# Splits of weights and token sums divided into sum, high part and low part, placed apart in the bilinear stage

## The chip, the core and the metric

The kernel runs on one core of a Trainium2 chip. The metric is the device time of the program in microseconds (us). Five engines work side by side, each through its own instructions in order: TensorE (PE, matmuls; PEld, its weight loads), VectorE (DVE), ScalarE (ACT), GpSimd (POOL) and SyncE (SP, which issues transfers). They wait for each other by semaphores. An engine that waits does nothing else.

## What is computed

Three layers follow each other: a linear recurrence over 768 steps (attention with a state), a mixture of eight experts, and a gated layer. The edits touch only the last one and what prepares it:

```python
def _moe2_ref(x, w_a, w_b, w_out) -> np.ndarray:
    a = x @ w_a
    b = x @ w_b
    return (a * b @ w_out).astype(np.float32)
```

Here x is 1536 tokens by 384, `w_a` and `w_b` are 384 by 1536 and `w_out` is 1536 by 384, all float32.

## The kernel before

**Splits.** A product with float32 operands is made of three passes of a faster matmul type. For that each operand x is split into a high part h (x rounded to that type) and a low part l = x - h, and the passes are h·h, l·h and h·l. A split is two instructions: ScalarE writes h (an ACTIVATE with Copy), VectorE waits for it and writes l (a TENSOR_TENSOR that subtracts). The helper `split` (L1013) issues both, one after the other. In the rows `wch`, `woh`, `xch` and `gh` are high parts, `wcl`, `wol`, `xcl` and `gl` low parts, of weights a and b, of `w_out`, of token columns and of the gated result.

**The bilinear stage.** The 1536 tokens are three tiles t of 512; the 1536 inner features are twelve blocks f of 128. The stage walks 36 items k = (r, t, f): three rounds r of four blocks f each, and in a round the three token tiles (`items`, L1466). Items 0 to 3 (`plain_mm`, L1507) compute a and b for 512 tokens directly, in 18 matmuls of 512 columns. From item 4 on (`gates_open` L1495, `gates` L1539) a bilinear scheme computes the same with 11 block products of 256 columns in three passes, 33 matmuls. It needs, beside the raw pieces (*singles*), sums and differences of weight pieces (`weights_sum`, L1351, three adds on VectorE into `wsum`, two buffers in turn) and of token columns (`columns_sum`, L1294, into `xsum`). These sums are split as well: 640 elements per partition for the weights of a block, 512 for each of five column pairs of a tile, of which three (0, 3, 4) are sums. Each item also has 12 matmuls of 384 columns for the product with `w_out` (`outs`, L1605), one item late.

**What an item does after its products.** ScalarE copies the first accumulators to `cross` (L1505, in plain items L1528). In a plain item VectorE then multiplies (`left`, L1537). From item 4 on it makes `shared` (L1565, L1567) and `left` (L1569, L1573, L1575) in five instructions; L1569 frees the accumulators that the next item's products overwrite, and L1575 ends the item's gate. Then ScalarE writes `gh` (L1582) and VectorE `gl` (L1587), at the start of the next item in program order. At the end of a round's four blocks, `leave` (L1628) evicts four accumulators, by ScalarE in round 0 (L1636) and by VectorE after.

**What sets the order.** Each engine's queue follows the order of the code. In item k come `gates_high(k-1)` and `gates_low(k-1)`, then the first products, then `ahead(k)` (L1655), then the rest of the gate. `ahead` prepares operands for later items, and what it puts on VectorE stands in front of the item's own `shared` and `left`. It is written out by hand for items 0 to 8; `later` (L1693) spreads the blocks of rounds 1 and 2 over items 8 to 14 and 20 to 26. Raw weights come two blocks at a time into two buffers (`load_group`, L1262); SyncE issues the next load when `m_w` and `m_wo` of a group's last block are done (`group_read`, L1375). Weight operands have five slots: the high half of block f waits until the last product of block f - 5 is through (`m_free_w`, `m_free_o`).

Of the kernel before, what the change touches and what calls it, by code (L numbers as in the profile page):

```python
# [24 lines left out]
ALU = mybir.AluOpType  # L25
# [43 lines left out]
def build(nc, dims, qk, v, vt, a, w_gate, w1, w2, wa, wb, wo, out, CAP):  # L69
# [37 lines left out]
    with ctx:  # L107
# [1149 lines left out]
        m_plain_h, m_plain_l, m_plain_w, m_plain, m_sum_read = ({} for _ in range(5))  # L1257
        NPL = 4
# [102 lines left out]
        def weights_low(f):  # L1361

            h_, l_ = lazy["wch"][:, f % NWS], lazy["wcl"][:, f % NWS]
# [45 lines left out]
        def begin_bilinear():  # L1409

            for f in range(GF):
                weights_begin(f)
                weights_single(f)
                split_o(f)
# [35 lines left out]
        with bl:  # L1450
# [204 lines left out]
            def ahead(k):  # L1655

                if k == 0:
                    weights_begin(2)
                    weights_single(2)
                    split_o(2)  # L1660
                    tag_rows()
                elif k == 1:
                    weights_begin(3)
                    weights_single(3)
                    split_o(3)
# [154 lines left out]
```

## Time and profile before

| what | value |
|---|---|
| median of 3 runs | 592.76 us (592.35 to 614.44) |
| the profiled execution | 591.82 us, its span 590.6 us |
| TensorE busy | 535.4 us (91%) |
| VectorE busy | 474.2 us (80%) |
| ScalarE busy | 312.0 us (53%) |
| bilinear stage | about 344 to 585 us of the span |

The profile is of one execution. Busy times are sums over an engine's instructions, and matmuls overlap in it: one is shown longer than the distance from its start to the next one's, so a TensorE that is shown busy is not at its peak. What the stage loses is read from start to start, and from the waits. The granted clock is TensorE's; 1.00 is 2.4 GHz and 0.50 is 1.2 GHz.

### The profile page before, as it was taken

The page shows a single profiled execution, that of the slowest core. Times are in us where ns is not written, and L with a number is a line of the kernel's source. Part 1 is how long each engine was busy: PE and PEld are TensorE (multiplying, and loading weights), DVE is VectorE, ACT ScalarE, POOL GpSimd, SP SyncE. Part 2 cuts the span into 40 slices and gives each one's busy share as a digit, 9 for nine tenths or more (in the row PEclk, how much of TensorE's full clock was granted, in tenths as well). Part 3 has the DMA queues.
Part 4 walks back from the last instruction along what each step waited for, and adds up shares of the span by engine and source line. Part 5 has one row for each costly group of instructions (what it writes and reads, how often), then busy time and mean ns, then how long its engine had stood idle before and what let it go on. Part 6 is the DMA issues. An engine that isn't in the chain of part 4 may idle for free.

```text
span 590.6 us, 11367 instructions
## 1 busy us (share of the span) xinstructions
PE 535.4 (91%) x4223; PEld 499.2 (85%) x4224; DVE 474.2 (80%) x1104; ACT 312.0 (53%) x725; POOL 48.7 (8%) x62
## 2 busy tenths in 40 slices
PE   1559996899999989999999999688999999989996
PEld 1327763799999989999999987687998999989995
DVE  5999999888798897777887767677788668887574
ACT  5656665846565677777787854424344323422211
POOL 1000000001121130000000005300000000002022
PEclk9867897999999989999999999899999999999999
DMA  8998033498231257656665472200022000001011
GB/s 317 290 384 308 15 160 79 168 282 225 71 93 51 71 160 256 245 201 202 220 232 201 158 82 82 80 1 1 0 82 82 1 1 2 0 1 41 14 55 53
DMA packets 46327, 73.36 MB, mean 124 GB/s; under 512 B 16520, under 2 KB 38792, under 8 KB 45384
## 3 DMA queue, kind: packets, MB, share of 16 engines
q1 hardware_dynamic: 44360, 67.97, 36.0%
q0 software_dynamic: 1920, 4.75, 2.5%
q8 instruction: 31, 0.51, 0.4%
q14 instruction: 16, 0.13, 0.1%
HBM read 55.76 MB, written 16.97 MB: 123 GB/s over the span
## 4 chain that ended last, share of the span: by engine, by line
PE 57%; DVE 28%; ACT 10%; issue 3%; DMA 1%; POOL 1%; SPq 0%; DVEq 0%; POOLq 0%
PE psum L1138 11%; PE psum L1194 11%; PE psum L1479 9%; PE psum L1598 5%; PE psum L912 4%; PE psum L713 4%; PE psum L863 3%; PE psum L914 3%; DVE left L1569 2%; ACT gh L1582 2%; DVE left L1573 2%; DVE left L1575 2%; PE psum L488 2%; DVE region L429 2%; DVE wcl L1017 2%
## 5 line engine op out<-in xcount | busy, mean ns | idle before, releaser
L1479 PE MATMUL psum<-xch,wch 128*128 128x256 f32 x352 | 100.6, 290 | 13.8 <-ACT cross L1505 6.0
L1479 PE MATMUL psum<-xch,wcl 128*128 128x256 f32 x352 | 98.2, 283 | 0.0
L1479 PE MATMUL psum<-xcl,wch 128*128 128x256 f32 x352 | 94.0, 282 | 0.0
L1582 ACT ACTIVATE gh<-left 128x512 fp32r<-128x512 f32 x36 | 22.7, 632 | 120.6 <-DVE left L1575 113.4
L1479 PEld LDWEIGHTS psum<-xch,wch 128*128 128x128 f32 x352 | 66.9, 190 | 18.1 <-ACT cross L1505 9.0
L1479 PEld LDWEIGHTS psum<-xch,wcl 128*128 128x128 f32 x352 | 66.8, 190 | 0.0
L1479 PEld LDWEIGHTS psum<-xcl,wch 128*128 128x128 f32 x352 | 64.7, 190 | 0.0
L1138 PE MATMUL psum<-xh,w1h 128*128 128x224 f32 x192 | 53.5, 278 | 1.6 <-DVE xl L1017 1.6
L1194 PE MATMUL psum<-hh,w2h 128*128 128x224 f32 x192 | 53.7, 280 | 0.0
L1138 PE MATMUL psum<-xh,w1l 128*128 128x224 f32 x192 | 53.5, 279 | 0.0
L1138 PE MATMUL psum<-xl,w1h 128*128 128x224 f32 x192 | 53.4, 278 | 0.0
L1194 PE MATMUL psum<-hh,w2l 128*128 128x224 f32 x192 | 52.6, 274 | 0.0
L1194 PE MATMUL psum<-hl,w2h 128*128 128x224 f32 x192 | 52.6, 274 | 0.0
L1598 PE MATMUL psum<-woh,gh 128*128 128x384 f32 x144 | 49.1, 341 | 1.0 <-DVE gl L1587 1.0
L1598 PE MATMUL psum<-woh,gl 128*128 128x384 f32 x144 | 48.7, 338 | 0.0
L1598 PE MATMUL psum<-wol,gh 128*128 128x384 f32 x144 | 48.6, 338 | 0.0
L1587 DVE TENSOR_TENSOR gl<-left,gh 128x512 fp32r<-128x512 f32 x36 | 24.9, 690 | 22.0 <-ACT gh L1582 21.9
L284 PE MATMUL psum<-region,ident 128*128 128x384 f32 (+1 forms) x42 | 23.9, 659 | 17.3 <-ACT region L294 12.1
L1138 PEld LDWEIGHTS psum<-xh,w1h 128*128 128x128 f32 x192 | 37.6, 196 | 1.9 <-DVE xl L1017 1.9
L1138 PEld LDWEIGHTS psum<-xh,w1l 128*128 128x128 f32 x192 | 37.6, 196 | 0.0
L1138 PEld LDWEIGHTS psum<-xl,w1h 128*128 128x128 f32 x192 | 37.6, 196 | 0.0
L1194 PEld LDWEIGHTS psum<-hl,w2h 128*128 128x128 f32 x192 | 36.9, 192 | 0.0
(220 smaller groups left out, 1447.0 us busy)
## 6 DMA issues: line engine op xcount, KB each, us to landing
raw<-w SPq DMA_DIRECT2D x14, 1536.0 KB, 6.5
sorted_x<-region SPq DMA_DIRECT2D x8, 579.0 KB, 14.0
queries<-qk SPq DMA_DIRECT2D x4, 1152.0 KB, 25.1
xrow<-sorted_x SPq DMA_DIRECT2D x7, 579.0 KB, 6.8
region<-x_rows SPq DMA_DIRECT2D x14, 288.0 KB, 3.4
queries<-w SPq DMA_DIRECT2D x2, 1536.0 KB, 14.5
x_rows<-region SPq DMA_DIRECT2D x5, 576.0 KB, 2.8
region<-a SPq DMA_DIRECT2D x2, 1152.0 KB, 9.2
```

The source lines that it names most:

```text
L284: nc.tensor.matmul(x, ident[:], x0[:, cut], start=True, stop=False)
L429: m = dve.done(tt(walk(o, [1, 2], [2 * D if n else -2 * D, w], [2, D]), walk(AT_Z[1] + s * W + n * D + i0 * PAIR, [SA, 2], [PAIR, w], [1, D]),
L713: m = nc.tensor.matmul(bank[2 + r][0:L, i * L:(i + 1) * L], XT[:, p, :], QT[:, p, :], start=True, stop=True)
L863: m = nc.tensor.matmul(bank[6 + r][0:C2, i * DE:i * DE + 2 * D], XS[x_at % NXS][:, r * YB + i, :], with_gate(p), start=True, stop=True)
L912: m = nc.tensor.matmul(o, SC[r][:, i, :], with_gate(p), start=True, stop=j == 0)
L914: m = nc.tensor.matmul(o[:, 0:DE], QT[:, p, :], Z[(j - 1) % 2][:, r, i, :], start=False, stop=True)
L1138: m = nc.tensor.matmul(bank[HB0 + f % 4][:, 0:cols], wx[:, c, f * P:(f + 1) * P], xx[:, c, 0:cols], start=c == 0 and i == 0, stop=c == KC ...
L1194: m = nc.tensor.matmul(bank[YB0 + c][:, 0:cols], wx[:, f, c * P:(c + 1) * P], xx[:, f, 0:cols], start=f == 0 and i == 0, stop=f == NF - 1 ...
L1479: m = nc.tensor.matmul(o, (wch, wcl)[i][:, f % NWS, w_, :], (xch, xcl)[j][t][:, x, :], start=start and n_ == 0, stop=stop and n_ == len(pa ...
L1582: m_g[k] = act.done(ss.activation(gh[k % GB3][:], left[:].rearrange("p i c -> p (i c)"), ACT.Copy))
L1587: m_g[k] = dve.done(tt(gl[k % GB3][:], left[:].rearrange("p i c -> p (i c)"), z32(gh[k % GB3][:]), ALU.subtract))
L1598: m = nc.tensor.matmul(bank[4 + s][:, 0:DM], gx[k % GB3][:, at:at + P], wx[:, f % NWS, :], start=f % FR == 0 and i == 0, stop=f % FR == FR ...
```

## The change

`split` is no longer used for the operands of the bilinear stage (the experts still use it). `weights_begin`, `weights_single`, `weights_low`, `split_o` and `columns` become `single_high` and `single_low`, `sums_high` and `sums_low`, `o_high` and `o_low`, and `columns_sum`, `columns_high` and `columns_low` are called one by one. Each `..._high` issues ScalarE's part alone, each `..._low` VectorE's part with its wait. `ahead` now lists these calls item by item up to item 26, and `later` is gone. VectorE's wait for a group of raw weights moves from `weights_begin` to the first add of `weights_sum`. The core of the diff, with `ahead` for item 3 alone (the other items are in the table behind it):

```diff
-        def columns(t, *ks):
-            for k_ in ks:
-                if k_ in X_SUM:
-                    columns_sum(t, k_)
-                columns_high(t, k_)
-                columns_low(t, k_)
...
-        def weights_begin(f):
+        def single_parts(f):
+
+            x, (a0, a1, a2, b0, b1, b2) = raw_ab(f)
+            h_, l_ = lazy["wch"][:, f % NWS], lazy["wcl"][:, f % NWS]
+            at = [(slice(0, 2), two(x, b1, a0, P)), (slice(2, 4), two(x, b2, a2, P)), (slice(4, 6), two(x, b0, a1, P))]
+            return [(h_[:, i], l_[:, i], y_) for i, y_ in (at if f < NPL else at[:2])]
+
+        def single_high(f):
 
             if f % GF == 0:
                 nc.scalar.wait_ge(s_g[f // GF % NRING], 48 * (f // GF // NRING + 1))
-                vv.wait_ge(s_g[f // GF % NRING], 48 * (f // GF // NRING + 1))
             if f >= NWS:
                 act.wait(m_free_w[f - NWS])
-
-        def weights_single(f):
-
-            x, (a0, a1, a2, b0, b1, b2) = raw_ab(f)
-            h_, l_ = lazy["wch"][:, f % NWS], lazy["wcl"][:, f % NWS]
-            split(h_[:, 0:2], l_[:, 0:2], two(x, b1, a0, P))
-            m_plain_w[f] = split(h_[:, 2:4], l_[:, 2:4], two(x, b2, a2, P))
-            if f < NPL:
-                m_plain_w[f] = split(h_[:, 4:6], l_[:, 4:6], two(x, b0, a1, P))
+            m_single_h[f] = [act.done(ss.activation(h_, x, ACT.Copy)) for h_, l_, x in single_parts(f)]
+
+        def single_low(f):
+
+            for m, (h_, l_, x) in zip(m_single_h[f], single_parts(f)):
+                dve.wait(m)
+                m_plain_w[f] = dve.done(tt(l_, x, z32(h_), ALU.subtract))
...
             w = wsum[f % 2]
+            if f % GF == 0:
+                vv.wait_ge(s_g[f // GF % NRING], 48 * (f // GF // NRING + 1))
             if f >= 2:
...
-        def weights_low(f):
-
-            h_, l_ = lazy["wch"][:, f % NWS], lazy["wcl"][:, f % NWS]
+        def sums_high(f):
+
             act.wait(m_ws[f])
             if f < NPL:
                 act.wait(m_plain[f])
-            m_w[f] = split(h_[:, 4:NWC], l_[:, 4:NWC], wsum[f % 2][:])
-
-        def split_o(f):
-            r = ring[f // GF % NRING][:, 2 * GA:2 * GA + GO].rearrange("p (f n) -> p f n", f=GF)
+            m_sums_h[f] = act.done(ss.activation(lazy["wch"][:, f % NWS, 4:NWC], wsum[f % 2][:], ACT.Copy))
+
+        def sums_low(f):
+
+            dve.wait(m_sums_h[f])
+            m_w[f] = dve.done(tt(lazy["wcl"][:, f % NWS, 4:NWC], wsum[f % 2][:], z32(lazy["wch"][:, f % NWS, 4:NWC]),
+                                 ALU.subtract))
+
+        def o_raw(f):
+            return ring[f // GF % NRING][:, 2 * GA:2 * GA + GO].rearrange("p (f n) -> p f n", f=GF)[:, f % GF, :]
+
+        def o_high(f):
+
             if f >= NWS:
                 act.wait(m_free_o[f - NWS])
-            m_wo[f] = split(lazy["woh"][:, f % NWS, :], lazy["wol"][:, f % NWS, :], r[:, f % GF, :])
+            m_o_h[f] = act.done(ss.activation(lazy["woh"][:, f % NWS, :], o_raw(f), ACT.Copy))
+
+        def o_low(f):
+
+            dve.wait(m_o_h[f])
+            m_wo[f] = dve.done(tt(lazy["wol"][:, f % NWS, :], o_raw(f), z32(lazy["woh"][:, f % NWS, :]), ALU.subtract))
...
-                    columns(1, 3, 4)
-                    weights_sum(2)
-                    weights_low(2)
+                    sums_high(2)
+                    columns_low(1, 4)
+                    columns_low(1, 2)
+                    columns_sum(2, 0)
+                    columns_sum(2, 3)
+                    columns_high(2, 0)
+                    columns_high(2, 3)
+                    sums_low(2)
+                    weights_sum(3)
```


What `ahead` puts on VectorE in each item (S: weight sum of a block, 3 instructions; W: low half of a weight sum, 640; s: singles' low halves, three of 256 for blocks 0 to 3 and two after; o: low half of `w_out`, 384; c+: column sum, 512; c-: column low half, 512):

| item | before | after |
|---|---|---|
| 0 | s o | S s o |
| 1 | s o S W | S 2c+ s o W |
| 2 | S W c- c- c+ c- | c+ S 3c- W |
| 3 | c+ c- c+ c- S W | 2c- 2c+ W S |
| 4 | S W | 2c- W |
| 5 | c- c- c+ c- | c+ 2c- |
| 6 | c+ c- c+ c- | c- 2c+ |
| 7 | c+ c- c+ c- | 2c- c+ |
| 8 | c+ c- s | c- S |
| 9 | S W | s W o |
| 10 | s S | S s |
| 11 | W o o | W S o |
| 12 | s S | s W o |
| 13 | W o S | S s |
| 14 | s W o | W o |
| 17, 18 | nothing | S s, then W o |
| 20 to 26 | s; S W; s S; W o o; s S; W o S; s W o | nothing; nothing; S s; W o S; s; W o S; s W o |

The order of the instructions on VectorE in item 3, between `gl` of item 2 and `gl` of item 3; before:

```order
L1302 TENSOR_TENSOR xsum<-y 128x512
L1319 TENSOR_TENSOR xcl<-xsum,xch 128x512
L1302 TENSOR_TENSOR xsum<-y 128x512
L1319 TENSOR_TENSOR xcl<-xsum,xch 128x512
L1357 TENSOR_TENSOR wsum<-raw 128x256
L1358 TENSOR_TENSOR wsum<-raw 128x256
L1359 TENSOR_TENSOR wsum<-raw 128x128
L1017 TENSOR_TENSOR wcl<-wsum,wch 128x640
L1537 TENSOR_TENSOR left<-cross,psum 128x512
L1587 TENSOR_TENSOR gl<-left,gh 128x512
```

and after:

```order
L1320 TENSOR_TENSOR xcl<-xsum,xch 128x512
L1320 TENSOR_TENSOR xcl<-y,xch 128x512
L1303 TENSOR_TENSOR xsum<-y 128x512 x2
L1371 TENSOR_TENSOR wcl<-wsum,wch 128x640
L1357 TENSOR_TENSOR wsum<-raw 128x256
L1358 TENSOR_TENSOR wsum<-raw 128x256
L1359 TENSOR_TENSOR wsum<-raw 128x128
L1551 TENSOR_TENSOR left<-cross,psum 128x512
L1601 TENSOR_TENSOR gl<-left,gh 128x512
```

Before, each low half (`xcl`, `wcl`) stands right behind the sum (`xsum`, `wsum`) that ScalarE has yet to round. After, the first two low halves belong to column pairs that ScalarE rounds in item 2, the 640 to the weight sum of item 2, and the two column sums get their low halves in item 4.

On VectorE in item 6, from its first instruction of `ahead` on; before:

```order
L1302 TENSOR_TENSOR xsum<-y 128x512
L1319 TENSOR_TENSOR xcl<-xsum,xch 128x512
L1302 TENSOR_TENSOR xsum<-y 128x512
L1319 TENSOR_TENSOR xcl<-xsum,xch 128x512
L1565 TENSOR_TENSOR shared<-cross 128x256
L1567 TENSOR_TENSOR shared<-psum,shared 128x256
```

and after:

```order
L1320 TENSOR_TENSOR xcl<-xsum,xch 128x512
L1303 TENSOR_TENSOR xsum<-y 128x512 x2
L1579 TENSOR_TENSOR shared<-cross 128x256
L1581 TENSOR_TENSOR shared<-psum,shared 128x256
L1583 TENSOR_TENSOR left<-psum,shared 128x512
```

Two sums with their two low halves became one low half, of a sum made in item 5, and two sums, whose low halves stand in item 7.

On ScalarE from `gh` of item 2 to the first instruction behind item 3's `gh`; before:

```order
L1582 ACTIVATE gh<-left 128x512
L1528 ACTIVATE cross<-psum 128x512
L1313 ACTIVATE xch<-xsum 128x512 x2
L1015 ACTIVATE wch<-wsum 128x640
L1582 ACTIVATE gh<-left 128x512
L1505 ACTIVATE cross<-psum 128x512
```

and after:

```order
L1596 ACTIVATE gh<-left 128x512
L1542 ACTIVATE cross<-psum 128x512
L1366 ACTIVATE wch<-wsum 128x640
L1314 ACTIVATE xch<-xsum 128x512 x2
L1596 ACTIVATE gh<-left 128x512
L1519 ACTIVATE cross<-psum 128x512
```

The 640-element high half now stands ahead of the two column high halves, directly behind `cross`, since its sum was made in item 2.

## Rows read from the trace of the kernel before

**Rows 1.** The page's first line: the span.
```profile
span 590.6 us, 11367 instructions
```

**Rows 2.** Windows of four stretches: busy us (count) per engine, clock, DMA share, GB/s.
```profile
455.00:495.00 40.00, 40.00 (x298) 40.00 (x297) 29.27 (x53) 12.78 (x23) 0.00 (x0) 1.00 0.00 1
...
373.70:377.00 3.30, 2.89 (x13) 2.89 (x14) 1.92 (x5) 1.84 (x3) 1.62 (x2) 0.50 0.03 1
...
397.00:400.40 3.40, 2.86 (x22) 2.66 (x23) 2.62 (x4) 1.13 (x3) 0.00 (x0) 1.00 0.00 0
...
209.80:213.10 3.30, 3.30 (x18) 3.30 (x17) 2.84 (x7) 1.07 (x3) 3.30 (x2) 0.50 0.67 178
```

**Rows 3.** Waits, 341 us to the end: who for whom, us, times, longest.
```profile
PE psum L1479 <- ACT cross L1505: 6.0, 13, 0.6
...
DVE wcl L1017 <- ACT wch L1015: 9.3, 15, 1.6
...
DVE xcl L1319 <- ACT xch L1313: 6.6, 10, 0.7
```

**Rows 4.** Timeline of TensorE (start, us, instruction) at four waits.
```profile
209.52 0.34 PE L1138 MATMUL psum<-xh,w1h 128*128 128x224 f32 x1 [1.56 <-DVE xl L1017]
...
367.03 0.44 PE L1598 MATMUL psum<-woh,gh 128*128 128x384 f32 x1 [1.03 <-DVE gl L1587]
...
374.11 0.58 PE L1479 MATMUL psum<-xch,wch 128*128 128x256 f32 x1 [4.73 <-DVE left L1537]
...
396.97 0.38 PE L1479 MATMUL psum<-xch,wch 128*128 128x256 f32 x1 [1.21 <-DVE left L1569]
```

**Rows 5.** Timeline of VectorE, items 2 to 3.
```profile
366.28 0.69 DVE L1587 TENSOR_TENSOR gl<-left,gh 128x512 fp32r<-128x512 f32 x1 [0.70 <-ACT gh L1582]
...
366.89 0.68 DVE L1302 TENSOR_TENSOR xsum<-y 128x512 f32<-128x512 f32 x1
...
368.27 0.69 DVE L1319 TENSOR_TENSOR xcl<-xsum,xch 128x512 fp32r<-128x512 f32 x1 [0.70 <-ACT xch L1313]
...
373.38 0.68 DVE L1537 TENSOR_TENSOR left<-cross,psum 128x512 f32<-128x512 f32 x1
...
374.75 0.69 DVE L1587 TENSOR_TENSOR gl<-left,gh 128x512 fp32r<-128x512 f32 x1 [0.70 <-ACT gh L1582]
```

**Rows 6.** Timeline of VectorE, item 13.
```profile
441.14 0.82 DVE L1017 TENSOR_TENSOR wcl<-wsum,wch 128x640 fp32r<-128x640 f32 x1 [0.35 <-ACT wch L1015]
...
441.88 0.55 DVE L1017 TENSOR_TENSOR wol<-raw,woh 128x384 fp32r<-128x384 f32 x1
...
442.35 0.42 DVE L1357 TENSOR_TENSOR wsum<-raw 128x256 f32<-128x256 f32 x1
...
443.22 0.42 DVE L1565 TENSOR_TENSOR shared<-cross 128x256 f32<-128x256 f32 x1
```

**Rows 7.** Timeline of VectorE, item 6.
```profile
395.32 0.42 DVE L1565 TENSOR_TENSOR shared<-cross 128x256 f32<-128x256 f32 x1
...
396.95 0.69 DVE L1573 TENSOR_TENSOR left<-left,psum 128x512 f32<-128x512 f32 x1
...
399.06 0.69 DVE L1587 TENSOR_TENSOR gl<-left,gh 128x512 fp32r<-128x512 f32 x1 [0.70 <-ACT gh L1582]
```

**Rows 8.** Timeline of VectorE: `gl` of items 0, 4, 9 and 29.
```profile
352.42 0.69 DVE L1587 TENSOR_TENSOR gl<-left,gh 128x512 fp32r<-128x512 f32 x1 [0.70 <-ACT gh L1582]
...
382.78 0.69 DVE L1587 TENSOR_TENSOR gl<-left,gh 128x512 fp32r<-128x512 f32 x1 [1.65 <-ACT gh L1582]
...
421.26 0.69 DVE L1587 TENSOR_TENSOR gl<-left,gh 128x512 fp32r<-128x512 f32 x1 [0.70 <-ACT gh L1582]
...
546.23 0.69 DVE L1587 TENSOR_TENSOR gl<-left,gh 128x512 fp32r<-128x512 f32 x1 [0.70 <-ACT gh L1582]
```

**Rows 9.** Instructions of the tile `tag`, 355 to 380 us: duration ns min/median/max.
```profile
L1445 POOL DMA_INDIRECT tag<-kept_tags,source x12: 992/1065/1527, 358.3 to 374.6; - x12
```

**Rows 10.** DMA issues: loads of `wo`, KB each, us to landing.
```profile
raw<-wo SPq DMA_DIRECT2D x6, 384.0 KB, 4.7
```

More of the change, by code:

```diff
@@ L1257, in build @@
         m_plain_h, m_plain_l, m_plain_w, m_plain, m_sum_read = ({} for _ in range(5))
+        m_single_h, m_sums_h, m_o_h = ({} for _ in range(3))
         NPL = 4
@@ L1411, in begin_bilinear @@
             for f in range(GF):
-                weights_begin(f)
-                weights_single(f)
-                split_o(f)
+                single_high(f)
+                o_high(f)
+                single_low(f)
+                o_low(f)
         trip(E - 2, False)
@@ L1667, in ahead @@
-                    weights_low(0)
-                elif k == 2:
-                    weights_sum(1)
-                    weights_low(1)
+                    weights_sum(1)
+                    columns_sum(1, 0)
+                    columns_sum(1, 3)
+                    single_high(3)
+                    o_high(3)
+                    sums_high(0)
+                    columns_high(1, 0)
+                    columns_high(1, 3)
+                    single_low(3)
+                    o_low(3)
+                    sums_low(0)
+                elif k == 2:
+                    columns_sum(1, 4)
+                    weights_sum(2)
+                    columns_high(1, 1)
+                    sums_high(1)
+                    columns_high(1, 4)
+                    columns_high(1, 2)
+                    columns_low(1, 0)
+                    columns_low(1, 3)
+                    columns_low(1, 1)
+                    sums_low(1)
@@ new lines, in ahead @@
+                    columns_low(0, 4)
+                    weights_sum(4)
+                    single_high(4)
+                    sums_high(4)
+                elif k == 9:
+                    o_high(4)
+                    single_low(4)
+                    sums_low(4)
+                    o_low(4)
+                elif k == 10:
+                    single_high(5)
+                    weights_sum(5)
+                    single_low(5)
+                    sums_high(5)
+                elif k == 11:
+                    sums_low(5)
+                    o_high(5)
+                    weights_sum(6)
+                    o_low(5)
+                    group_read(5)
+                    single_high(6)
+                    sums_high(6)
+                elif k == 12:
+                    o_high(6)
+                    single_low(6)
+                    sums_low(6)
+                    o_low(6)
+                    single_high(7)
+                elif k == 13:
+                    weights_sum(7)
+                    single_low(7)
+                    sums_high(7)
+                    o_high(7)
+                elif k == 14:
+                    sums_low(7)
+                    o_low(7)
+                    group_read(7)
+                elif k == 17:
+                    weights_sum(8)
+                    single_high(8)
+                    sums_high(8)
+                    single_low(8)
+                elif k == 18:
+                    o_high(8)
+                    sums_low(8)
+                    o_low(8)
+                elif k == 22:
+                    weights_sum(9)
+                    single_high(9)
+                    single_low(9)
+                    sums_high(9)
+                elif k == 23:
+                    o_high(9)
+                    sums_low(9)
+                    o_low(9)
+                    weights_sum(10)
+                    single_high(10)
+                elif k == 24:
+                    sums_high(10)
+                    single_low(10)
+                elif k == 25:
+                    o_high(10)
+                    sums_low(10)
+                    o_low(10)
+                    weights_sum(11)
+                    single_high(11)
+                elif k == 26:
+                    sums_high(11)
+                    o_high(11)
+                    single_low(11)
+                    sums_low(11)
+                    o_low(11)
```

76 lines of the change are left out of this document (24 added, 52 removed).

## The prediction

> **What bounds the kernel now.** I read the page first for the span [rows 1], then windows of the last stage for rate and clock, its waits, and the timelines of TensorE and VectorE in it. The edits touch only that stage and the splits just ahead of it. Everything earlier runs the same instructions in the same order, so a gain or loss must come from the 36 items.
>
> An unhindered item keeps TensorE busy without a hole: 298 matmul records in the 40.00 us from 455 to 495 [rows 2]. An item from 4 on has 33 + 12 = 45 matmuls and so costs 45 x 40.00 / 298 = 6.04 us. That is the floor. The stage does not run at it. TensorE stands 6.0 us in 13 pieces for `cross` [rows 3], 4.73 us for `left` of item 3 (374.11) and 1.21 us for `left` of L1569 (396.97) [rows 4]. Behind those waits stands VectorE, which in the first ten items takes longer over an item than TensorE. But part of VectorE's time there is no work: it stands 9.3 us for ScalarE's high half of a weight (`wcl`, 15 times) and 6.6 us for that of a token column (`xcl`, 10 times) [rows 3]. In item 3 a sum starts at 366.89 and its low half at 368.27, though an instruction of 512 elements occupies VectorE for 0.61 us (start to start, 366.28 to 366.89). The other 0.77 us is ScalarE's latency, which VectorE sits out in order [rows 5].
>
> **What the change removes.** The splits and their arithmetic stay, so no instruction is saved: a sum now stands some instructions ahead of its high half, and the low half again later. What goes is VectorE's standing between the three. I price the items by VectorE's start-to-start intervals that hold no wait: 0.61 us for 512 elements (above); 0.74 for 640, 0.47 for the 384 of `wol`, and 0.87 for the three adds of a weight sum, of which the first, 256 elements, takes 0.33 or 0.34 if 0.14 per 128 elements (0.61 - 0.47) is taken off [rows 6]. I use 0.34. An item's own work from 4 on is 395.32 to 399.06 plus the 0.61 of `gl`: 4.35 us, with ScalarE's `gh` in it, which stays [rows 7]. For a plain item it is 373.38 to 374.75 plus 0.61 = 1.98 us [rows 5].
>
> *Items 1 to 3.* Before, `gl` of item 0 starts at 352.42 [rows 8] and that of item 3 at 374.75 [rows 5]: 22.33 us. After, item 1 holds a weight sum, two column sums, three singles, one `wol` and one 640: 0.87 + 1.22 + 1.02 + 0.47 + 0.74 + 1.98 = 6.30. Item 2 holds a column sum, a weight sum, three column lows and one 640: 0.61 + 0.87 + 1.83 + 0.74 + 1.98 = 6.03. Item 3 holds two lows, two sums, one 640 and a weight sum: 2.44 + 0.74 + 0.87 + 1.98 = 6.03. Together 18.36, a gain of **3.97 us**. TensorE still waits at item 4: `left` of item 3 comes at 352.42 + 18.36 - 1.37 = 369.41, and TensorE starts 0.73 later (as 373.38 to 374.11), at 370.1. Before, it was through at 374.11 - 4.73 = 369.4; it had lost 1.03 at 367.03 for `gl` of item 2 [rows 4] and some restart time with it. That `gl` comes at 364.75 after, so it is through near 368, and about 2 us of the wait remain.
>
> *Item 4.* Before, `gl` to `gl`, 374.75 to 382.78 = 8.03 us [rows 5, 8], set by TensorE's late start, by its clock and by ScalarE's four evictions ahead of `gh`, not by the splits. These stay: gain 0, with one open term. After the 4.73 us wait the granted clock was 0.50 from 373.7 to 377.0, that is 1.2 GHz; 13 matmuls stand in 2.9 busy us there, where 13 x 0.134 = 1.7 would do at 2.4 GHz [rows 2]: it cost about 1.2 us. Will it fall after 2 us? It fell after a wait of 1.56 us (209.52, then 0.50) and did not after 1.21 (396.97, then 1.00) [rows 2, 4]. 2 lies beyond the one that fell, so I take that it falls again: 0. If not, 1.2 us more are gained.
>
> *Items 5 to 9.* Before, 382.78 to 421.26 = 38.48 us [rows 8]. After, items 5, 6 and 7 have three instructions of 512 each: 1.83 + 4.35 = 6.18. Item 8 has 0.61 + 0.87 + 4.35 = 5.83, so TensorE's 6.04 holds. Item 9: 0.68 + 0.74 + 0.47 + 4.35 = 6.24. Sum 30.82, gain **7.66 us**.
>
> *Items 10 to 29.* Before, 421.26 to 546.23 = 124.97 [rows 8]; twenty items at the floor are 120.8. The 0.62 us by which VectorE falls behind in items 5 to 9 is made up in the items without splits (15, 19, 21): 4.79. Against it: from the end of one item's last product to the start of the next one's, TensorE has 33 of its 45 matmuls to do, at least 33 x 0.134 = 4.4 us; VectorE and ScalarE need 396.95 to 399.06 = 2.11 [rows 7], `cross` of about 0.6 and some 0.2 of release, 2.9. So VectorE may be 1.5 us behind before TensorE feels it. Items 9 to 13 put it 1.35 behind (6.24, 5.89, 6.44, 7.09 with the four small gate instructions, 5.89 against 5 x 6.04), which fits. Items 22 to 26 put it 2.0 behind (10.48 of splits and four evictions on top of 5 x 4.35), some 0.4 too much. Gain **4.4 us**.
>
> *Items 30 to 35 and the tail* have no split: 0.
>
> Sum 3.97 + 0 + 7.66 + 4.4 = **16.0 us**. The profiled execution took 591.82 us (span 590.6 [rows 1]), 0.94 below the median of 592.76. It would take 575.8, and the median becomes 592.76 - 16.0 = **576.8 us**.
>
> **Edits priced at nothing.** ScalarE gets the same high halves; its fullest item of these, 2, holds `gh`, `cross`, four columns and one 640, about 3.5 us at VectorE's prices in an item of 6. Its waits for a free weight slot (`m_free_w`, `m_free_o`) stand two items or more behind the work they wait for, as before. Without that cover ScalarE would be the next to be late, by its `gh`. No low half moves nearer to its use: `sums_low(7)` for item 15 stays in 14, that of 10 for item 26 in 25. SyncE's loads wait for `m_w[1]`, some 2 us later than before, and for `m_w[3]`, earlier.
>
> **The rivals.**
> (a) *The late rounds give nothing*: VectorE is behind in items 9 to 13 and 22 to 26, and if its own work takes a few tenths longer per item than priced, TensorE waits there as before. 4.4 us go: 581.2. For it: the margin is 0.15 us in the one run of items and negative in the other. Against: a 512-element row takes 0.68 or 0.69 us wherever it stands [rows 5, 7, 8]. 6%.
> (b) *VectorE is held by GpSimd.* The twelve `tag` gathers (median 1065 ns [rows 9]) fall in 358.3 to 374.6, where VectorE now has fewer holes. If each blocked it for its length, 12 x 1.07 = 12.8 us come back: 589.6. Against: in that stretch a sum took 0.68 and a low half 0.69, as at 399 us without a gather [rows 5, 7]. 3%. The Trainium skill, page "SBUF — State Buffer", section "Who interferes with whom", has this rule: VectorE with two SBUF inputs and a GpSimd instruction that reads SBUF share a port pair as an exclusive lock, and the loser blocks for the whole instruction. By that rule items 1 to 4 would stretch; the unstretched rows do not bear it out.
> (c) *The change doesn't do what it says*: the low halves meet unfinished high halves all the same, so the 15.9 us of VectorE's waits [rows 3] stay, and the time with them: 592.8. Against: at least one other VectorE instruction of 0.61 us stands between nearly every sum and its low half, and often a whole item. 3%.
> (d) *The other side, slower.* The wait for a group of raw weights moves onto VectorE's first add of a sum (weights 4 and 8, items 8 and 17), in order ahead of the item's own work. If the group were late, VectorE stands, and with it `left` and TensorE. A load lands 4.7 us after its issue [rows 10]; issued after `m_w[1]` near 364 it is there by about 370 and wanted near 395. It would have to be 25 us late to cost anything and 25 + 16 = 41 to turn the sign; at 60 the time is 576.8 + 35 = 611.8. 2%.
>
> **How the numbers follow.** The main case has 86%: 576.8, its own range 574 to 579. The low end takes a clock that does not fall (-1.2), no overshoot (-0.4), no lag before item 10 (-0.6) and scatter between runs, like the 0.9 above, of which one is enough: 573. The high end reaches (a): 582. A measurement here can tell about 2% from no change, 580.9 us. Faster holds the main case and a part of (a): 0.87. Same takes the rest of (a), (b) and (c): 0.10. Slower, with (d): 0.03.
>
> **What would show it.** VectorE's waits for `wch` and `xch` fall from 15.9 us to under 3. The `gl` rows of items 5 to 9 stand about 6.2 us apart. TensorE's wait at item 4 is near 2 us, and the clock of the next 3 us is 0.50. The waits of L1479's matmuls for `cross` are nearly gone. The prediction is wrong if those `gl` rows stand wider, if VectorE's 512-element rows grow beyond 0.69, or if a new wait stands on VectorE's first weight add.

## The result, and the profile after

The changed kernel takes 571.84 us (median of 4 runs, 571.42 to 572.1) against 592.35 us (median of 3, 591.99 to 592.76): a ratio of 0.9653, 95% interval 0.9634 to 0.9672. Disturbed runs, over 1.5% longer than the fastest of their kernel, as one of before at 614.44 us, are left out of all medians here. The change is faster by 20.5 us where 16.0 were forecast, and the time lies 1.2 us below the low end of the range. The profiled execution took 571.79 us.

The page of the changed kernel (busy us, share of the span, instructions; the chain that ended last by engine; the group of products that start an accumulation, with TensorE's idle time ahead of it):

```profile
span 570.5 us, 11362 instructions
...
PE 528.4 (93%) x4223; PEld 495.5 (87%) x4224; DVE 471.4 (83%) x1104; ACT 311.4 (55%) x725; POOL 48.6 (9%) x62
...
PE 79%; DVE 11%; ACT 7%; issue 2%; DMA 1%; POOL 1%; DVEq 0%; POOLq 0%
...
L1493 PE MATMUL psum<-xch,wch 128*128 128x256 f32 x352 | 98.1, 283 | 2.2 <-DVE left L1551 2.0
```

and the last two of these on the page of before, which the rows ahead don't have:

```profile
PE 57%; DVE 28%; ACT 10%; issue 3%; DMA 1%; POOL 1%; SPq 0%; DVEq 0%; POOLq 0%
...
L1479 PE MATMUL psum<-xch,wch 128*128 128x256 f32 x352 | 100.6, 290 | 13.8 <-ACT cross L1505 6.0
```

TensorE's idle time ahead of these products fell from 13.8 to 2.2 us, and the chain that ended last went over from VectorE (28% to 11%) to TensorE (57% to 79%). The waits from 335 us to the end (who for whom, us in total, times, longest) answer to [rows 3]:

```profile
DVE gl L1601 <- ACT gh L1596: 21.4, 30, 1.2
...
PE psum L1493 <- DVE left L1551: 2.0, 1, 2.0
...
DVE wcl L1347 <- ACT wch L1341: 0.7, 1, 0.7
...
DVE wol L1386 <- ACT woh L1381: 0.3, 1, 0.3
...
PE psum L1493 <- ACT cross L1519: 0.2, 1, 0.2
```

VectorE's 15.9 us of waits for `wch` and `xch` are down to 0.7, and TensorE's 6.0 us for `cross` to 0.2. (The 3.1 us for the columns of tile 0, ahead of item 0, are the same in both kernels and in neither sum.) No wait has taken their place. TensorE's weight loads (PEld) stand ahead of its matmuls and wait longer than they do: in the stage they stood 19.7 us before (9.0 for `cross`, 8.9 for `left`, 1.8 for `gl`) and 3.4 after (0.7, 2.3 and 0.4), which is most of what the stage gains. VectorE in items 1 to 9 (start, us, instruction); of the item boundaries, `gl`, those of items 0, 3, 4, 5, 7, 8, 9 and 29 stand here:

```profile
350.88 0.69 DVE L1601 TENSOR_TENSOR gl<-left,gh 128x512 fp32r<-128x512 f32 x1 [0.70 <-ACT gh L1596]
...
366.19 0.81 DVE L1371 TENSOR_TENSOR wcl<-wsum,wch 128x640 fp32r<-128x640 f32 x1
366.92 0.41 DVE L1357 TENSOR_TENSOR wsum<-raw 128x256 f32<-128x256 f32 x1
...
367.79 0.67 DVE L1551 TENSOR_TENSOR left<-cross,psum 128x512 f32<-128x512 f32 x1
369.16 0.69 DVE L1601 TENSOR_TENSOR gl<-left,gh 128x512 fp32r<-128x512 f32 x1 [0.70 <-ACT gh L1596]
...
375.90 0.69 DVE L1601 TENSOR_TENSOR gl<-left,gh 128x512 fp32r<-128x512 f32 x1 [1.15 <-ACT gh L1596]
...
382.06 0.69 DVE L1601 TENSOR_TENSOR gl<-left,gh 128x512 fp32r<-128x512 f32 x1 [0.70 <-ACT gh L1596]
...
394.38 0.69 DVE L1601 TENSOR_TENSOR gl<-left,gh 128x512 fp32r<-128x512 f32 x1 [0.70 <-ACT gh L1596]
...
400.20 0.69 DVE L1601 TENSOR_TENSOR gl<-left,gh 128x512 fp32r<-128x512 f32 x1 [0.70 <-ACT gh L1596]
...
406.43 0.69 DVE L1601 TENSOR_TENSOR gl<-left,gh 128x512 fp32r<-128x512 f32 x1 [0.70 <-ACT gh L1596]
...
526.28 0.69 DVE L1601 TENSOR_TENSOR gl<-left,gh 128x512 fp32r<-128x512 f32 x1 [0.70 <-ACT gh L1596]
```

In item 3, a low half (366.19), a sum (366.92) and the item's own `left` (367.79) follow each other without a hole. The `gl` rows give the blocks of the forecast. The table has them for every profiled execution of either kernel that the study gave, in the order in which they were taken (five of before, three of after):

| from `gl` to `gl`, us | before | forecast | after |
|---|---|---|---|
| items 1 to 3 | 22.33 to 22.34 | 18.36 | 18.29, 18.27, 18.28 |
| item 4 | 8.02, 8.10, 8.09, 9.30, 9.27 | 8.03 | 6.74, 6.75, 8.24 |
| items 5 to 9 | 38.49 to 38.51 | 30.82 | 30.52, 30.52, 30.52 |
| items 10 to 29 | 124.94 to 124.98 | 120.6 | 119.85, 119.81, 119.69 |
| items 30 to 35 | 34.81 to 34.86 | 34.8 | 34.72, 34.75, 34.73 |
| sum | 228.62, 228.74, 228.71, 229.97, 229.94 | 212.6 | 210.12, 210.10, 211.46 |
| experts' first matmul (L1138) to `gl` 0 | 142.90, 141.33, 141.33, 141.35, 141.35 | as before | 141.25, 141.26, 141.24 |

The first pair of profiles differs by 20.0 us of span: 18.5 in the stage, 1.65 between the experts' first matmul and `gl` of item 0. There, at the experts' entry, which the change does not touch, the clock had fallen before [rows 2: 209.8 to 213.1] and did not fall after, though TensorE waited the same 1.56 us [rows 4]. Windows of the changed kernel: behind the wait at item 4, at the experts' entry, and in the middle of the stage (busy us and count of PE, PEld, DVE, ACT, POOL; then clock, DMA share, GB/s):

```profile
368.50:371.90 3.40, 3.38 (x28) 3.38 (x29) 2.74 (x5) 2.37 (x4) 2.48 (x4) 1.00 0.03 1
209.70:213.10 3.40, 3.40 (x31) 3.40 (x32) 3.40 (x8) 2.55 (x7) 3.31 (x3) 1.00 0.66 172
455.00:495.00 40.00, 40.00 (x299) 40.00 (x299) 31.92 (x60) 12.66 (x25) 0.00 (x0) 1.00 0.00 1
```

Behind item 4's wait the clock is 1.00 too, where before it was 0.50. The predicted wait itself is there, in TensorE's timeline:

```profile
368.52 0.38 PE L1493 MATMUL psum<-xch,wch 128*128 128x256 f32 x1 [1.97 <-DVE left L1551]
```

### The profile page after: what moved, and what is told of

It is laid out like the page before. It is cut to its first block, busy times and chain, and to the rows that moved or that the text cites. A ratio compares the mean times of both kernels' runs of the same rounds, so it can differ in the third digit from the quotient of the medians.

```text
span 570.5 us, 11362 instructions
## 1 busy us (share of the span) xinstructions
PE 528.4 (93%) x4223; PEld 495.5 (87%) x4224; DVE 471.4 (83%) x1104; ACT 311.4 (55%) x725; POOL 48.6 (9%) x62
## 4 chain that ended last, share of the span: by engine, by line
PE 79%; DVE 11%; ACT 7%; issue 2%; DMA 1%; POOL 1%; DVEq 0%; POOLq 0%
PE psum L1493 20%; PE psum L1138 11%; PE psum L1194 11%; PE psum L1612 11%; PE psum L912 4%; PE psum L713 4%; PE psum L863 3%; PE psum L284 3%; PE psum L914 3%; PE psum L285 2%; ACT region L474 2%; PE psum L488 2%; PE psum L478 1%; PE psum L466 1%; PE psum L1096 1%
## 5 line engine op out<-in xcount | busy, mean ns | idle before, releaser
L1493 PE MATMUL psum<-xch,wch 128*128 128x256 f32 x352 | 98.1, 283 | 2.2 <-DVE left L1551 2.0
L1493 PE MATMUL psum<-xch,wcl 128*128 128x256 f32 x352 | 97.8, 282 | 0.0
L1493 PE MATMUL psum<-xcl,wch 128*128 128x256 f32 x352 | 93.7, 281 | 0.0
L1493 PEld LDWEIGHTS psum<-xch,wch 128*128 128x128 f32 x352 | 66.3, 188 | 3.2 <-DVE left L1551 2.3
L1493 PEld LDWEIGHTS psum<-xch,wcl 128*128 128x128 f32 x352 | 66.0, 188 | 0.0
L1493 PEld LDWEIGHTS psum<-xcl,wch 128*128 128x128 f32 x352 | 64.3, 189 | 0.0
L1138 PE MATMUL psum<-xh,w1h 128*128 128x224 f32 x192 | 52.7, 275 | 1.6 <-DVE xl L1017 1.6
L1138 PE MATMUL psum<-xh,w1l 128*128 128x224 f32 x192 | 52.7, 275 | 0.0
L1138 PE MATMUL psum<-xl,w1h 128*128 128x224 f32 x192 | 52.7, 274 | 0.0
L284 PE MATMUL psum<-region,ident 128*128 128x384 f32 (+1 forms) x42 | 24.2, 668 | 17.2 <-ACT region L294 13.0
L1138 PEld LDWEIGHTS psum<-xh,w1h 128*128 128x128 f32 x192 | 36.9, 192 | 1.9 <-DVE xl L1017 1.9
L884 ACT ACTIVATE region<-region 96x56 f32<-96x56 f32 x112 | 27.5, 328 | 17.2 <-DVE region L874 11.8
L1138 PEld LDWEIGHTS psum<-xh,w1l 128*128 128x128 f32 x192 | 36.9, 192 | 0.0
L1194 PEld LDWEIGHTS psum<-hh,w2l 128*128 128x128 f32 x192 | 36.9, 192 | 0.0
```

The costliest lines, as they stand in the source:

```text
L284: nc.tensor.matmul(x, ident[:], x0[:, cut], start=True, stop=False)
L884: m_zr[n] = act.done(ss.activation(z_re[:, r, i, :], z_sum[:, r, i, :], ACT.Copy, scale=Wr[:, p:p + 1]))
L1138: m = nc.tensor.matmul(bank[HB0 + f % 4][:, 0:cols], wx[:, c, f * P:(f + 1) * P], xx[:, c, 0:cols], start=c == 0 and i == 0, stop=c == KC ...
L1194: m = nc.tensor.matmul(bank[YB0 + c][:, 0:cols], wx[:, f, c * P:(c + 1) * P], xx[:, f, 0:cols], start=f == 0 and i == 0, stop=f == NF - 1 ...
L1493: m = nc.tensor.matmul(o, (wch, wcl)[i][:, f % NWS, w_, :], (xch, xcl)[j][t][:, x, :], start=start and n_ == 0, stop=stop and n_ == len(pa ...
```

## The experiments

Two questions: is the gain VectorE's standing between sum, high and low part, block by block, and is the excess over the forecast the clock?

### Both kernels again

The kernel before and the changed one, both unedited.

> The kernel before, unchanged, profiled a second time. Theory 1 (the clock falls by the moment at which a run meets the wait): the two half-speed stretches that cost time in the first profile, after the experts' first wait (209.8 us) and after the wait of item 4 (373.7 us), need not both return; where the first is missing, the bilinear stage begins 1.4 us earlier and the span is about 589.2. Theory 2 (each wait has its fall, whatever the run): both return and the span is 590.6 within 0.5.

> The changed kernel, unchanged, profiled a second time. Theory 1 (the clock falls by the moment): in this profile the wait at the experts' entry (1.6 us) or that of item 4 (2.0 us) may have a half-speed stretch behind it, which neither had in the first one; the span is then 571.7 to 573.2 in place of 570.5. Theory 2 (a wait of this length never has one here): the span is 570.5 within 0.5 and the granted clock 1.00 from 102 us to the end.

Measured: 592.75 us for before, ratio to its twin 1.000 (0.9979 to 1.0021); 574.25 us for after (571.94, 574.62, 574.23, 574.27), ratio 0.9686 (0.9648 to 0.9725). The blocks repeat (table), and the clock stayed at 1.00 behind item 4's wait in after again. In before, the clock did not fall at the experts' entry this time, as theory 1 allowed; but the span was 592.9 us and not the 589.2 expected, since the experts began at 213.26 us instead of 209.52. So the stage's gain holds (228.74 against 210.10), and part of the first 20.5 was the clock at a place ahead of it.

### Once more, later, for the clock

The changed kernel in six more runs; the kernel before in three single runs, each with a comment line added at its end.

> The changed kernel once more, for its times beside the version with the tags early and for one more look at the clock. Theory 1 (the clock falls by the moment): times in two clusters, near 571.8 and near 574.3 us, by what the clock did before 215 us, with 1.3 us more where it fell at item 4. Theory 2: one cluster within 0.7 us.

> The kernel before, a third profile. Theory (the stage costs the same in every run of it, and the runs differ ahead of it): gl 0 to gl 35 is 228.6 to 228.8 us, with the clock at 0.50 behind the wait of item 4; the start of the experts lies near 209.6 or near 213.4 us. Rival (the old stage varies: its waits of 1.2 us let the clock fall in some runs too): gl 0 to gl 35 of 230 us or more in one of three.

> The kernel before, a fourth profile; the same expectation as for the third one.

> The kernel before, a fifth profile; the same expectation as for the third one.

After: 573.80 us (571.48 to 575.22), ratio 0.9663 (0.9639 to 0.9688); the times fall into two clusters, as theory 1 had it (571.48 and 572.28; 573.66 to 575.22). Its profile shows the fall that the prediction took for granted, behind a wait of the same size. TensorE's timeline and the window behind it:

```profile
369.29 0.41 PE L1493 MATMUL psum<-xch,wch 128*128 128x256 f32 x1 [1.91 <-DVE left L1551]
```

```profile
369.50:372.90 3.40, 3.40 (x17) 3.40 (x17) 2.74 (x5) 2.14 (x4) 2.69 (x3) 0.50 0.05 1
```

Seventeen matmuls stand where 28 stood in the same length above, and item 4 took 8.24 us instead of 6.74: the fall costs 1.5 us. The three of before took 590.46, 592.13 and 592.00 us. I had expected one sum of the stage near 228.7 us for all; two of them have 1.2 us more, because the clock stayed at 0.50 for longer behind the same 4.7 us wait (windows of the second of the three):

```profile
372.00:375.40 3.40, 2.33 (x11) 2.34 (x12) 2.58 (x6) 1.28 (x3) 2.27 (x2) 0.50 0.04 1
375.40:378.80 3.40, 3.40 (x18) 3.40 (x18) 1.90 (x4) 0.64 (x1) 0.00 (x0) 0.50 0.21 47
```

So either kernel's item 4 moves by 1.2 to 1.5 us from run to run, with nothing changed in it.

### Undoing one part at a time

Each kernel puts sums, high and low parts of one part of the stage together again as before (columns together: token columns of items 3 to 8; late together: weights of rounds 1 and 2, items 8 to 26; first together: items 0 to 3). The core of each:

```diff
 elif k == 6:                            # columns together
-    columns_low(2, 4)
-    columns_sum(0, 0)
-    columns_high(0, 0)
+    columns_sum(2, 0)
+    columns_high(2, 0)
+    columns_low(2, 0)
     columns_sum(0, 3)
     columns_high(0, 3)
+    columns_low(0, 3)
...
 elif k == 9:                            # late weights together
-    o_high(4)
-    single_low(4)
+    weights_sum(4)
+    sums_high(4)
     sums_low(4)
-    o_low(4)
...
 elif k == 3:                            # first items together
-    sums_high(2)
+    columns_sum(1, 3)
+    columns_high(1, 3)
+    columns_low(1, 3)
+    columns_sum(1, 4)
+    columns_high(1, 4)
     columns_low(1, 4)
-    columns_low(1, 2)
...                                      # the columns of tile 2 go too
+    weights_sum(2)
+    sums_high(2)
     sums_low(2)
-    weights_sum(3)
```

> The changed kernel with the columns of tiles 2 and 0 as before: sum, high part and low part next to each other, in items 5 to 8 (their first two sums leave item 3). Theory (VectorE's standing between a sum and its low part is the cost): gl to gl of items 5 to 8 returns to 7.95, 8.33, 8.33 and about 7.0, +7.3 us; item 3 is 1.2 us shorter; gl of item 0 to gl of item 35 goes from 210.1 to about 216.2 us. Rival (the gain of items 5 to 8 came from the earlier start and the clock of item 4): these items stay under 6.6 us.

> The changed kernel with items 8 to 14 and 20 to 26 as before (sum, high and low part of weights 4 to 11 next to each other, in the old places). Theory: gl to gl of items 10 to 29 returns from 119.8 to about 124.9 us and item 9 from 6.2 to 6.9; items 1 to 7 do not change; gl 0 to gl 35 is about 215.8 us. Rival (these items were bound by TensorE and gained from a better start alone): 119.8 to 121.

> The changed kernel with items 0 to 4 as before; the two columns that had gone ahead into items 3 and 4 stand in items 5 to 8, sums, high parts and low parts apart. Theory: items 1 to 3 take 22.3 us again, the wait at item 4 is 4.7 us and the clock behind it 0.50 (item 4: 8.0 us); items 5 to 7 hold four instructions of 512 and take 6.8 us each without any wait for ScalarE; gl 0 to gl 35 is about 217.5 us. Rival (VectorE at 6.8 us per item is covered by TensorE's other work): items 5 to 7 stay at 6.2.

| block, us | after | columns together | late together | first together | before |
|---|---|---|---|---|---|
| items 1 to 3 | 18.29 | 17.08 | 18.29 | **22.32** | 22.33 |
| item 4 | 6.74 | 6.75 | 8.27 | 8.10 | 8.02 |
| items 5 to 9 | 30.52 | **38.06** | 31.10 | 32.93 | 38.49 |
| items 10 to 29 | 119.85 | 119.84 | **124.79** | 119.80 | 124.97 |
| one run, us | 571.79 | 578.24 | 582.69 | 581.89 | 591.82 |

Each part gives its own block back, to within 0.5 us of before, and leaves the others (the first block's 17.08 has two column sums fewer; the 32.93 holds columns that this order leaves for items 5 to 8, the 31.10 a weight sum moved to item 9; item 4 differs by the clock, which fell in late and first together, so that late together took 217.18 us from `gl` 0 to `gl` 35 for the 215.8 expected). Waits from 335 us on, columns together:

```profile
DVE xcl L1320 <- ACT xch L1314: 4.5, 7, 0.7
...
PE psum L1493 <- DVE left L1583: 2.6, 3, 1.2
PE psum L1493 <- ACT cross L1519: 2.3, 5, 0.5
```

and late weights together:

```profile
DVE wcl L1371 <- ACT wch L1366: 3.5, 8, 0.8
...
PE psum L1493 <- ACT cross L1519: 3.1, 8, 0.6
```

The same waits as in [rows 3] come back, on the operand that was put together: first VectorE's for ScalarE, then TensorE's for `cross` or `left`. First together has the 4.7 us wait at item 4 again, and the fall behind it.

### The high part right ahead of the low part

Sums stay where the change has them; every high part of a sum moves down to its low part.

```diff
 elif k == 3:
-    sums_high(2)
-    columns_high(2, 0)
-    columns_high(2, 3)
+    columns_high(1, 4)
     columns_low(1, 4)
+    columns_high(1, 2)
     columns_low(1, 2)
     columns_sum(2, 0)
     columns_sum(2, 3)
+    sums_high(2)
     sums_low(2)
...
```

> The changed kernel with each high part moved behind the instruction ahead of its low part, on ScalarE; sums and low parts keep their places on VectorE. It asks which of the two distances pays. Theory (the sum must stand ahead; a high part issued behind cross of the same item is ready about 0.4 to 1.2 us after VectorE comes to it, once per item): items 6, 7, 8 and 9 grow by that, the sum of VectorE's waits for wch and xch is 3 to 7 us, and gl 0 to gl 35 is 212 to 215 us. Rival (only the distance from high to low part counts): the waits return to about 15.9 us and gl 0 to gl 35 to over 222 us.

One run, 578.87 us. Blocks 18.72, 8.20 (the clock fell behind a 2.4 us wait), 32.18, 122.22, 34.75. Its waits:

```profile
DVE wcl L1371 <- ACT wch L1366: 3.0, 7, 1.2
DVE xcl L1320 <- ACT xch L1314: 2.7, 5, 1.5
```

The stage takes 216.06 us. Beside the profiles with the same fall at item 4 that is 4.6 more than after (211.46) and 12.6 less than before (228.62). Most of the gain is therefore the distance from sum to high part; that from high to low adds 0.4 or 0.5 us in most of the items that have such a split (0.95 in item 23). The high part then stands behind the item's `cross` on ScalarE and directly ahead of a waiting VectorE.

### Is VectorE still the bound in items 5 to 7?

One spare add of 512 elements in each of these items (its result is not used).

```diff
 elif k == 5:
+    spare_add()
     columns_sum(2, 4)
```

> The changed kernel with one more addition of 512 elements per partition on VectorE in each of items 5, 6 and 7 (it writes a tile that nothing reads). Theory (VectorE is still the bound of items 5 to 13 and TensorE has at most 1.5 us of cover): gl to gl of items 5 to 7 goes from 6.16 to 6.77 us, TensorE gets new waits for left or cross, and the time grows by 1.4 to 1.8 us to about 573.5. Rival (after the change VectorE's work is off the path, as its 17% of idle time suggests): 0 within 0.4 us.

575.42 us, ratio 0.9697 (0.9653 to 0.974); the changed kernel had 574.25 us in the same job, and the two intervals overlap. By `gl`, items 5, 6 and 7 took 6.76 us each instead of 6.16, the whole price of an add. VectorE's timeline, `gl` of items 5 and 6; TensorE's, first products of items 7 and 8; and TensorE's wait for `cross` (0.2 us, once, in after):

```profile
386.44 0.69 DVE L1601 TENSOR_TENSOR gl<-left,gh 128x512 fp32r<-128x512 f32 x1 [0.70 <-ACT gh L1596]
...
393.20 0.69 DVE L1601 TENSOR_TENSOR gl<-left,gh 128x512 fp32r<-128x512 f32 x1 [0.70 <-ACT gh L1596]
...
390.58 0.28 PE L1493 MATMUL psum<-xch,wch 128*128 128x256 f32 x1
...
397.34 0.28 PE L1493 MATMUL psum<-xch,wch 128*128 128x256 f32 x1
...
PE psum L1493 <- ACT cross L1519: 1.1, 3, 0.5
```

The rows of the two engines say different things. In the changed kernel `gl` stands 6.16 us apart, VectorE's own price, but the starts of TensorE's items 5 to 10 stand 6.04 to 6.08 us apart, its floor: VectorE falls behind and TensorE does not feel it yet. With the adds TensorE starts items 6 and 7 after 6.08 and 6.06 us too, but items 8 and 9 after 6.76 and 6.78 (390.58 to 397.34 is the first of these). Behind item 4's wait of 2.0 us the clock fell here. Beside the third profile of after, where it fell as well, the stage takes 213.22 us for 211.46: 1.76 more, nearly the three adds' 1.8. So the adds cost nearly their full time, though TensorE had not stood for VectorE in these items without them, and though VectorE is idle 17% of the span.

### The wait at item 4, longer and gone

Two spare adds in item 3 make it longer. Two other edits shorten it: `tag_rows()`, VectorE's and GpSimd's work that stood in item 0, moves to the end of `begin_bilinear`; and, in the second kernel, block 1's weight sum moves from item 1 to item 0 as well.

```diff
 elif k == 3:                            # longer wait
+    spare_add(0)
+    spare_add(1)
     sums_high(2)
...
 def begin_bilinear():                   # tags early; tags and sum early
     for f in range(GF):
         ...
+    tag_rows()
...
 if k == 0:
     weights_sum(0)
+    weights_sum(1)                      # tags and sum early alone
     ...
-    tag_rows()
 elif k == 1:
-    weights_sum(1)                      # tags and sum early alone
```

> The changed kernel with two additions of 512 elements on VectorE ahead of left of item 3 (they write tiles that nothing reads), so that the wait at item 4 is 2.0 + 1.2 = 3.2 us. Theory (longer wait, likelier fall: 2.0 us had none in the changed kernel's two profiles and one in two of its variants, 4.7 us had one each time): gl 0 to gl 3 is 19.5 us, the clock behind the wait is 0.50, item 4 takes 8.2 us, gl 0 to gl 35 about 212.8 us. Rival (the length of the wait does not matter, chance alone): item 4 at 6.75 as likely as not; gl 0 to gl 35 then 211.3 us.

> The changed kernel with the nine small instructions of the tag rows moved from item 0 on VectorE to the end of the first two blocks' splits, where VectorE stands 1.80 us for ScalarE's first high half of the columns. Theory (VectorE's queue ahead of item 4 is what TensorE waits for there): left of item 3 comes 1.5 us earlier, the wait at item 4 falls from 2.0 to 0.5 us, and the time falls by 1.5 us to about 570.3. Rival (something other than VectorE's load sets that wait, or TensorE gives it back later): the time stays within 0.4 us of the changed kernel's.

> The changed kernel with the tag rows early (as in the run with them alone) and with the weight sum of block 1 moved from item 1 to item 0, where VectorE stands 0.66 us for ScalarE's high half of block 2. Theory: left of item 3 comes 1.53 + 0.66 = 2.2 us earlier than in the changed kernel, so the wait at item 4 (2.0 us) is gone, the clock has nothing to fall for there, and the time is 2.0 us less when the clock did not fall and 3.4 less when it did: against the changed kernel of the same call about 2.0 to 2.7 us less in the median. Rival (TensorE then waits elsewhere, for gl of item 2 or for the columns): under 1.5 us less.

Longer: one run, 577.9 us; items 1 to 3 took 19.49, the wait was 3.1 us, and the clock stayed at 0.50 through nearly all of item 4's products. Item 4 took 9.47 us where 8.2 were expected, and the stage 214.0 for 212.8: the fall was forecast, its length was not.

```profile
371.95 0.58 PE L1493 MATMUL psum<-xch,wch 128*128 128x256 f32 x1 [3.12 <-DVE left L1551]
```

```profile
371.90:375.30 3.40, 3.35 (x15) 3.35 (x16) 2.30 (x4) 2.29 (x4) 2.79 (x3) 0.50 0.04 1
375.30:378.10 2.80, 2.80 (x16) 2.80 (x15) 1.87 (x4) 0.08 (x1) 1.31 (x2) 0.50 0.44 109
```

Tags early: 573.02 us, ratio 0.9654 (0.9602 to 0.9706), 1.2 us under the changed kernel's 574.25 in the same job, with overlapping intervals. The experts' first matmul to `gl` 0 takes 139.72 us instead of 141.25 and the wait is 0.5 us; the stage's blocks are those of after, without a fall. Tags and sum early: 571.66 us, ratio 0.9634 (0.9607 to 0.9662), beside 573.80 us (0.9663) for the changed kernel in the same job. Items 1 to 3 take 17.43 us, and the first product of item 4 follows the product with `w_out` ahead of it without a wait; the granted clock is 1.00 from 368.5 to 371.9 us:

```profile
368.53 0.34 PE L1613 MATMUL psum<-wol,gh 128*128 128x384 f32 x1
368.71 0.28 PE L1494 MATMUL psum<-xch,wch 128*128 128x256 f32 x1
```

That is the best version here, by about 2 us of medians; the two intervals still overlap.

### The clock in all profiles

| TensorE's wait, us | profiles | clock then 0.50 | stayed 1.00 |
|---|---|---|---|
| item 4, 3.1 to 4.7 | 7 | all | none |
| item 4, 1.9 to 2.4 | 6 | late together, three adds, high by low, after (third) | after (first, second) |
| item 4, 0 to 0.8 | 3 | none | columns together, tags early, tags and sum early |
| experts' entry, 1.54 to 1.57 | 16 | 5: before (first), first together, three adds, longer wait, tags and sum early | 11: the others |

The rows at the experts' entry are the cleanest: the same instructions, the same wait, and the clock falls in 5 of 16, each time 0.3 to 1.0 us behind the wait's end. At item 4 the length does not tell the two apart either: 1.90 and 1.97 us stayed, 1.91, 1.97, 1.98 and 2.40 fell. What decides it no run here varied on purpose; that stays open.

## Why the prediction was off, by its own steps

**Right: what bounded the stage, and what went.** VectorE stood in order between a sum and its low part, and TensorE waited behind it. The waits fell from 15.9 to 0.7 us (under 3 was named), `gl` of items 5 to 7 stand 6.16 us apart (6.18 named), L1493's waits for `cross` are nearly gone, the wait at item 4 is 2.0 us (about 2 named). Items 1 to 3 came out at 18.29 us for 18.36. The undoing of each part shows that each block's gain belongs to its own splits.

**The step that failed: item 4.** "2 lies beyond the one that fell, so I take that it falls again: 0." One wait that fell and a shorter one that did not were read as a threshold. The runs show no such threshold: behind waits of 1.5 to 2.4 us the clock fell in 9 cases of 22, and at the experts' entry, whose wait of 1.56 us the forecast took as one that falls, it stayed up in 11 profiles of 16. In the first profile of after it did not fall at item 4, and 1.28 us were gained that stood at 0. Where it fell, in the third, item 4 took 8.24 us. Both outcomes were priced nearly right (8.03, and 1.2 us less); what failed was to choose one of them.

**Not in the sum at all: the clock where nothing is changed.** "A gain or loss must come from the 36 items." Between the first two profiles 1.65 us came from the stretch ahead of item 0, 1.57 of them the fall at the experts' entry (142.90 against 141.33). It is not a gain of the change: the fall is there in one profile of five of before, in none of three of after and in four of the eight variants. The low end of the range, 573, held terms for item 4's clock, for lag and overshoot and for scatter, but none for this; with 1.6 us more the median would have been 573.4, inside the range. The later medians of the same kernel, 574.25 and 573.80, are inside it.

**Mis-sized: items 5 to 29.** Forecast gains 7.66 and 4.4, measured 7.97 and 5.12. The lag with which VectorE enters stood at zero in the sum. TensorE's timeline, first products of items 5, 10 and 30:

```profile
374.66 0.28 PE L1493 MATMUL psum<-xch,wch 128*128 128x256 f32 x1
...
404.98 0.28 PE L1493 MATMUL psum<-xch,wch 128*128 128x256 f32 x1
...
526.01 0.28 PE L1493 MATMUL psum<-xch,wch 128*128 128x256 f32 x1
```

`gl` of the item before comes 1.24 us (375.90), 1.45 (406.43) and 0.27 (526.28) behind these. VectorE so enters item 5 about 1 us later behind TensorE than it enters item 30. 0.45 of that are ScalarE's four evictions ahead of `gh` in item 4 (`gl` at 375.90 waits 1.15 us, elsewhere 0.70); the rest are item 4's own splits and what item 3 left. VectorE then had no wait for TensorE in item 8, and by `gl` the item did not run at TensorE's 6.04 but at VectorE's own price: 394.38 to 400.20 = 5.82, priced 5.83 in the same step and set aside. And items 10 to 29 make up 1.45 - 0.27 = 1.18 us, not 0.62. TensorE itself takes 526.01 - 404.98 = 121.03 us there, 6.05 per item; the floor of 6.04 [rows 2] and the 0.4 us of overshoot together said 121.2. Over items 5 to 29 as a whole TensorE took 526.01 - 374.66 = 151.35 us, where the forecast's 30.82 + 120.57 say 151.39; what the `gl` rows gain beyond the forecast is the lag that VectorE loses on the way, 1.24 - 0.27 = 0.97.

One reading was wrong and did no harm, since it served only to test the cover: item 12 was priced 7.09 us with the four small gate instructions and took 6.30. They run in the 0.70 us in which VectorE waits for `gh` anyway (424.20 to 425.05, and `gl` then starts without a wait). Items 9 to 13 put VectorE 30.75 - 5 x 6.04 = 0.55 us behind, not 1.35.

The sum for the first pair of profiles: 4.04 + 1.28 + 7.97 + 5.12 + 0.09 in the stage and 1.65 at the experts' entry, less 0.11 ahead of it, are 20.04 us. Of the 4.0 us beyond the forecast, 1.28 + 1.65 = 2.9 are nearly all clock and 1.2 are sizes, less that 0.1. The median missed by 5.0 (576.8 for 571.84): the other 0.9 is scatter, since the forecast carried over the 0.94 us by which the median of before lay above its profiled run, and after's median lies 0.05 above its own. With the clock down at item 4 on both sides, as the prediction had it, the stage gains 228.62 - 211.46 = 17.2 us. As a mean over all the profiles it gains 229.20 - 210.56 = 18.6.

**The rivals.** (a) fell: items 10 to 29 gained more than priced, not nothing, and late together shows what they would have cost. (b) fell: items 1 to 3 took 18.29 us where 18.36 were priced, with VectorE's 512-element instructions at 0.67 to 0.69 us beside the twelve gathers (instructions of the tile `tag`: ns min/median/max, first and last start):

```profile
L1459 POOL DMA_INDIRECT tag<-kept_tags,source x12: 997/1076/1637, 356.8 to 373.0; - x12
```

The Trainium skill, page "SBUF — State Buffer", section "Who interferes with whom", has a VectorE instruction with two SBUF inputs contend with a GpSimd instruction that reads SBUF. The same section of the Trainium skill infers that writing DMA descriptors needs the write side of the shared ports, of which a TENSOR_TENSOR takes only the read side. Which of the two fits a gather no run here tests; no 512-element row beside the twelve is longer than 0.69 us. (c) fell, by the waits. (d) fell: in the waits from 335 us to the end VectorE has none for a load of weights.

**What stays open.** The medians over all sets together are 592.6 us (39 runs of before) and 573.0 us (14 of after): 19.6 us apart, 1.0 more than the stage. Some of that is the experts' entry (one fall in five against none in three, 0.3 us in the mean); the rest must lie ahead of it: the experts begin anywhere from 209.5 to 213.3 us in before alone. In the three of the 16 profiles in which the granted clock was 0.50 throughout from 65 to 72 us (before again, tags early, late together) they begin at 213.3 to 213.5, in the other 13 at 209.5 to 210.8. Why after should meet the better ones more often, or whether it does, these runs don't settle. The first four runs, 571.4 to 572.1, are all from the faster of the two clusters into which the 14 fall (571.4 to 572.3 and 573.7 to 575.2), so that the first median overstates the gain by about 1 us.

## What to carry to other kernels

In an engine that runs in order, an instruction that waits for another engine's answer to its own last result costs the round trip, 0.77 us here behind a 512-element sum; put the other items' instructions into the gap, and price the items anew by the engine's start-to-start intervals without waits, which came out within 1% here, item 12 apart; small instructions that fit into a remaining wait cost nothing. Carry the lag with which an engine leaves one block into the next, or the sum puts it into the wrong block or loses it (1.0 us here). A wait behind which the clock has once been seen to fall may or may not be followed by a fall the next time: both outcomes belong into the range, in places that the change doesn't touch too.

## What the runs showed of the hardware that I had not expected

The granted clock fell to 0.50 (1.2 GHz) behind the same 1.54 to 1.57 us wait in 5 profiles of 16, and behind 1.9 to 2.4 us in 4 of 6; behind 0.8 us and less it fell in none of 3, behind 3.1 us and more in all 7, and in before it stayed down for longer in some profiles than in others (item 4: 8.0 to 8.1 or 9.3 us). One fall costs 1.5 us at item 4 (8.24 for 6.74) and 1.6 at the experts' entry (142.90 for 141.33).
